# Both MLP slices first in TensorE's step, scores two tiles ahead, and VectorE's pair maximum in mid-step

### What is the reference?

```python
# q, k, v: (2, 8, 576, 64)
scores = (q @ k.T) / sqrt(64)
kth    = 32nd largest of each row
scores = where(scores >= kth, scores, -1e9)
attn   = exp(scores - max); attn /= attn.sum() + 1e-9
x = (attn @ v) as (1152, 512)
h = x @ w_in                      # 512 -> 2048
x = (h * sigmoid(h)) @ w_out      # 2048 -> 512
P = exp(x @ w_gate - max)         # 1152 x 8
repeat 8: P /= P.sum(1) + 1e-9; P /= P.sum(0) + 1e-9; P *= N / E
out = sum over e of P[:, e] * (relu(x @ w1[e]) @ w2[e])   # 512 -> 1024 -> 512
```

### Which lines change?

TensorE now does both slices at the beginning of its step, with the transposition of a new head between them, then the values, the spread sums, the transposed probabilities, and last the scores, of the tile two steps ahead and no longer one. The outputs of the values move to another PSUM bank. VectorE scales the outputs one step later and early in its step, and from the second quarter on takes the maximum of the pairs in the middle of its step. ScalarE copies the scores second in its step, and the head's copies and both high parts have new places. GpSimd makes the low part of some slices ahead of the sum of the pairs.

```diff
@@ TensorE: transpose_probs, weigh_values, spread_sums
                 need(pe, pT_copied, tile)
-                need(pe, o_copied, units_by(tile - 1))
...
                 need(pe, o_copied, unit)
+                pe.wait_ge(kq_ready, heads_by(tile + 5))
...
-                            last = pe.matmul(ps_t[D * j:D * (j + 1), 1, XO:XO + P],
+                            last = pe.matmul(ps_kq[D * j:D * (j + 1), 0, RO:RO + P],
...
-                pe.wait_ge(kq_ready, heads_by(tile + 4))
+                pe.wait_ge(kq_ready, heads_by(tile + 5))
@@ TensorE
             transpose_head(1, 0)
+            scores_of(1)
             for step in STEPS:
                 silu_slice(slice_at(step, 0))
+                transpose_head(head_at(step + 2), units_by(step - 4))
+                silu_slice(slice_at(step, 1))
                 if step < NT + FIRST_SLICE:
-                    keep_clock(ps_m[:, 1, 0:P], 4)
-                if step + 1 < ALL:
-                    scores_of(step + 1)
-                if values_last(step):
-                    silu_slice(slice_at(step, 1))
+                    keep_clock(ps_m[:, 1, 0:P], 10)
                 if 0 <= step - 3 < ALL:
                     weigh_values(step - 3)
-                if 0 <= step - 3 < ALL:
                     spread_sums(step - 3)
-                if not values_last(step):
-                    silu_slice(slice_at(step, 1))
-                if step < NT + FIRST_SLICE:
-                    keep_clock(ps_m[:, 1, 0:P], 6)
                 if 0 <= step - 2 < ALL:
                     transpose_probs(step - 2)
-                transpose_head(head_at(step + 2), units_by(step - 3))
+                if step + 2 < ALL:
+                    scores_of(step + 2)
@@ ScalarE
                     copy_pT(step - 3)
-                g_high(slice_at(step - 1, 0))
+                if step + 1 < ALL:
+                    copy_scores(step + 1)
+                if not low_early(step):
+                    g_high(slice_at(step - 1, 0))
+                g_high(slice_at(step - 1, 1))
                 if step % NT == 3 and NT <= step < ALL + NT:
                     split_output(step // NT - 1, 2)
                 take_slice(slice_at(step, 0))
-                if step + 1 < ALL:
-                    copy_scores(step + 1)
+                copy_kq(head_at(step + 2))
                 if 0 <= step - 3 < ALL:
                     widen_inverse(step - 3)
                 if 0 <= step - 2 < ALL:
                     exp_scores(step - 2)
                 if 0 <= step - 1 < ALL:
                     scale_max(step - 1)
-                g_high(slice_at(step - 1, 1))
+                if 0 <= step - 2 < ALL:
+                    guard_sum(step - 2)
+                take_slice(slice_at(step, 1))
+                if step < ALL + 22:
+                    split_pieces(pieces_at(step, 0))
                 if 0 <= step - 3 < ALL:
                     copy_output(step - 3)
-                if 0 <= step - 2 < ALL:
-                    guard_sum(step - 2)
-                if step < ALL + 22:
-                    split_pieces(pieces_at(step, 0))
                 if 0 <= step - 1 < ALL:
                     penalise(step - 1)
+                if low_early(step + 1):
+                    g_high(slice_at(step, 0))
                 if step < ALL + 22:
                     split_pieces(pieces_at(step, 1))
-                take_slice(slice_at(step, 1))
-                copy_kq(head_at(step + 2))
@@ VectorE
                     invert_sum(step - 3)
+                if 0 <= step - 4 < ALL:
+                    scale_output(step - 4)
...
                     remove_lower(step - 1)
+                if NT <= step + 1 < ALL:
+                    fold(step + 1)
...
-                if step + 1 < ALL:
+                if step + 1 < min(ALL, NT):
                     fold(step + 1)
...
-                if 0 <= step - 3 < ALL:
-                    scale_output(step - 3)
@@ GpSimd
                     lower_scores(step - 2)
-                if NT <= step < ALL:
-                    sum_pairs(step)
                 if low_early(step):
                     g_low(slice_at(step - 1, 0))
                 if NT <= step < ALL:
+                    sum_pairs(step)
                     take_upper(step)
```

More of the change, by code:

```diff
@@ L145, in split_at @@
     return SPLITS.get(step)
-def values_last(step):
-    return step == ALL + 2
 def taken_early(step):
@@ L327, in build @@
         ps_sums = ps_gate[:, LT:LT + E]
-        XO, RO = P, QT
+        RO = QT
         idented, made = sem("idented"), sem("made")
@@ L573, in weigh_values @@
                                 i = 2 * pp + j
-                                last = pe.matmul(ps_t[D * j:D * (j + 1), 1, XO + REST * pp:XO + REST * (pp + 1)],
+                                last = pe.matmul(ps_kq[D * j:D * (j + 1), 0, RO + REST * pp:RO + REST * (pp + 1)],
                                                  v_nat[0:keys_in(c), GROUP * h + i, c, :],
@@ L848, in copy_output @@
                     act.copy(xt_f32[:, 2 * h:2 * h + 2, 2 * P:QT],
-                             ps_t[:, 1, XO:XO + 2 * REST].rearrange("p (c n) -> p c n", c=2)).then_inc(o_copied, 1)
+                             ps_kq[:, 0, RO:RO + 2 * REST].rearrange("p (c n) -> p c n", c=2)).then_inc(o_copied, 1)
                 else:
                     need(act, xt_lo_done, KD * (tile // NT - 1) + h // 2 + 1)
-                    act.copy(xt_f32[:, h // 2, P * r:P * (r + 1)], ps_t[:, 1, XO:XO + P]).then_inc(o_copied, 1)
+                    act.copy(xt_f32[:, h // 2, P * r:P * (r + 1)], ps_kq[:, 0, RO:RO + P]).then_inc(o_copied, 1)
             def split_output(qr, a):
```

### What did one profiled run look like?

How to read it: one execution, slowest core, us unless ns; L and a number is a source line. 1 busy time by engine, 2 the same in 40 slices (tenths; PEclk the granted TensorE clock), 3 DMA queues, 4 the chain that set the end, 5 groups by cost and what they waited for, 6 DMA issues and landing times.

```text
span 1224.7 us, 24996 instructions
## 1 busy us (share of the span) xinstructions
PE 1199.5 (98%) x8335; PEld 1067.0 (87%) x8335; DVE 783.1 (64%) x2340; ACT 551.2 (45%) x1361; POOL 597.3 (49%) x543
## 2 busy tenths in 40 slices
PE   7999999999999999999999999999999999999998
PEld 6788788887887998899899899898898998998997
DVE  7999989989998238867454454454453453453553
ACT  5887777877777354241231332331331322322420
POOL 4777767767767344732623614615515416416310
PEclk9999999999999999999999999999999999999999
DMA  6967463854544632202202202202102101012002
GB/s 171 338 203 297 180 227 111 273 201 154 217 156 199 260 153 70 69 1 69 69 1 69 69 0 69 69 0 69 61 8 69 46 22 69 21 47 69 0 0 77
DMA packets 72943, 130.25 MB, mean 106 GB/s; under 512 B 42016, under 2 KB 42016, under 8 KB 63648
## 3 DMA queue, kind: packets, MB, share of 16 engines
q1 hardware_dynamic: 71648, 128.98, 30.1%
q10 hardware_dynamic: 1216, 0.30, 0.1%
HBM read 110.12 MB, written 19.14 MB: 106 GB/s over the span
## 4 chain that ended last, share of the span: by engine, by line
PE 83%; ACT 5%; DVE 4%; issue 4%; POOL 3%; ACTq 0%; DVEq 0%; POOLq 0%
PE banks L512 24%; PE banks L514 24%; PE banks L513 24%; PE banks L583 3%; PE banks L548 2%; PE banks L669 2%; PE banks L557 2%; POOL g_lo L1393 1%; ACT probs L812 1%; PE banks L574 1%; DVE upper_left L1073 1%; DVE stats L1062 1%; POOL probs L1435 1%; ACT pT L837 1%; PE banks L597 1%
## 5 line engine op out<-in xcount | busy, mean ns | idle before, releaser
L1408 POOL TENSOR_TENSOR w_lo<-wu_raw,w_hi 128x512 fp32r<-128x512 f32 x64 | 82.7, 1304 | 381.1 <-ACT w_hi L915 381.1
L512 PE MATMUL banks<-xo_lo,w_hi 128*128 128x288 f32 x896 | 266.1, 297 | 1.4 <-DVE xo_lo L1163 1.3
L513 PE MATMUL banks<-xo_hi,w_lo 128*128 128x288 f32 x896 | 264.4, 295 | 0.0
L514 PE MATMUL banks<-xo_hi,w_hi 128*128 128x288 f32 x896 | 263.5, 294 | 0.0
L1317 DVE SCALAR_TENSOR_TENSOR x<-banks,plan_e,x 128x512 f32<-128x512 f32 x126 | 94.6, 751 | 239.2 <-PE banks L514 237.9
L512 PE MATMUL banks<-wd_lo,h_hi 128*128 128x512 f32 x576 | 224.9, 390 | 0.0
L514 PE MATMUL banks<-wd_hi,h_hi 128*128 128x512 f32 x576 | 224.5, 390 | 0.0
L513 PE MATMUL banks<-wd_hi,h_lo 128*128 128x512 f32 x576 | 224.4, 390 | 0.0
L1234 DVE TENSOR_TENSOR parts_f<-banks,parts_f 128x288 f32<-128x288 f32 x320 | 145.3, 456 | 73.2 <-PE banks L514 70.6
L987 ACT ACTIVATE h_hi<-parts_f 128x288 fp32r<-128x288 f32 x192 | 84.9, 445 | 236.9 <-DVE parts_f L1234 236.9
L512 PEld LDWEIGHTS banks<-xo_lo,w_hi 128*128 128x128 f32 x896 | 168.0, 187 | 4.3 <-issue 1.7
(11 more groups left out here) (128 smaller groups left out, 2450.6 us busy)
## 6 DMA issues: line engine op xcount, KB each, us to landing
wu_raw<-in_moe_w_dram SPq DMA_DIRECT2D x32, 512.0 KB, 4.0
wd_raw<-in_moe_w_dram SPq DMA_DIRECT2D x32, 512.0 KB, 4.1
wu_hi<-kept_up_hi SPq DMA_DIRECT2D x14, 1024.0 KB, 5.0
wu_lo<-kept_up_lo SPq DMA_DIRECT2D x14, 1024.0 KB, 7.3
wd_hi<-kept_down_hi SPq DMA_DIRECT2D x14, 1024.0 KB, 5.5
wd_lo<-kept_down_lo SPq DMA_DIRECT2D x14, 1024.0 KB, 7.9
q_nat<-in_q_dram SPq DMA_DIRECT2D x60, 72.0 KB, 2.9
wu_raw<-in_moe_w_in_dram SPq DMA_DIRECT2D x8, 512.0 KB, 5.3
```

The costliest lines, as they stand in the source:

```text
L512: pe.matmul(to, a_hi, b_lo, start=first, stop=False, skip_group_check=added)
L513: pe.matmul(to, a_lo, b_hi, start=False, stop=False, skip_group_check=added)
L514: return pe.matmul(to, a_hi, b_hi, start=False, stop=last, skip_group_check=added)
L1408: pool.tensor_tensor(w1_lo[:, i], w1_operand(i), w1_hi[:, i].bitcast(F32), ALU.subtract).then_inc(lo_split["up"], 1)
```

### How fast was the old version?

| what | before |
|---|---|
| median of 3 runs | 1226.57 us |
| profiled execution | 1226.48 us |
| its span | 1224.7 us |
| TensorE busy, share of the span | 1199.5 us, 98% |
| VectorE busy | 783.1 us, 64% |
| ScalarE busy | 551.2 us, 45% |
| GpSimd busy | 597.3 us, 49% |
| VectorE busy, 60 to 110 us | 49.45 of 50 us |

### What happened to the run time?

The edit hardly moved the run time (+0.42%).

| | before | after |
|---|---|---|
| median of 5 runs | 1226.68 us | 1232.35 us |
| ratio to before | | 1.0042, 95% interval 1.003 to 1.0053 |
| span of the profiled execution | 1224.7 us | 1230.2 us |
| first up slice begins | 116.33 us | 119.55 us |
| first up slice of the last quarter begins | 410.06 us | 416.42 us |

The last four rows are of one profiled execution each, and executions of the kernel before differ by up to 2.3 us. The start alone can differ by 2 us: in the profiled execution of the kernel before the fifth penalty begins at 36.27 us, in one of the same kernel with a spare fourth buffer (1228.54 us) at 38.32 us, in the changed kernel at 36.86 us. So a part of the 3.2 us before the first slice can be such spread.

A forecast was written before the change was run, and what follows sets the result against it. TensorE was taken as the bound from the second quarter on, VectorE before; 6.5 us of waits plus 4 us of entries less 4 us for the loop gave 6.5 us, so 1220 us, 8 in 10 between 1213 and 1229 us.

The forecast's parts named there:

- The named waits of TensorE go, 6.5 us: From 110 to 400 us, TensorE's waits for copied probabilities and half those for g's low part go, gaining about 6.5 us.
- Two slices side by side save entries, 4 us: On TensorE, some 25 slice entries of about 0.1 us, with exits costing nearly as much, disappear: about 4 us gained.
- A tighter loop, take back 4 us: Penalty, subtraction, copy and the rest of VectorE's step make a 5.3 us loop, near TensorE's 5.4 us; costs 4 us.
- The first quarter should not move: Up to 110 us VectorE is the bound and keeps its order, so this stretch should keep its time.
- The way to the other side, at 1231 us: ScalarE's tanh and high parts behind the copy lengthen 18 two-up-slice steps by 0.5 us: about 1231 us; chance of slower 0.21.

### Why the forecast of faster was wrong

**The main cause.** The change puts ScalarE's copy of a new score tile second in its step, right behind the penalty of the tile whose buffer the copy overwrites. GpSimd must first subtract that penalty, 1.43 us, and ScalarE stands still meanwhile, 0.9 us on average in 67 of 72 tiles, 59.4 us in all against 5.8 us before. All that ScalarE does for TensorE, the exponential above all, queues behind. With a fourth score buffer, and every order of the change kept, the wait vanishes and the kernel takes 1220.0 us: 12.3 us less than the changed kernel. The same buffer in the kernel before changes nothing (1226.6 us against 1227.7 us, ratio 0.9995, interval 0.9985 to 1.0004). So the slowdown is that wait, made by the new order together with three buffers. Of the 12 us, 2.8 us lie before the first slice (119.55 us against 116.72 us) and 9.3 us in the stage from there to the last quarter's first slice (296.9 us against 287.6 us). In that stage 8.2 of the 9.3 us are gone from just ahead of TensorE's transposed probabilities, which need the exponential.

**"The named waits of TensorE go, 6.5 us": right.** From 110 to 420 us they were 4.5 us for the copied probabilities and 4.1 us for the low parts of g; the changed kernel has none of the first and 1.0 us of the second, 7.6 us less. The gain could not be seen because in the same time 6.5 us of waits for the exponential, in 19 places, took their room. With the wait for the buffer gone, none of those are left there.

**"Two slices side by side save entries, 4 us": wrong in sign.** The count was right: between the first slice and the last quarter's first, TensorE goes into a slice 93 times before the change and 68 times after. But I looked only at the edges of slices and not at the neighbours that the new order makes elsewhere. TensorE's timeline before the change, from the spread sums (L597, the inverse row sums, transposed) through a slice and the transposed probabilities (L557) to the next slice:

```profile
280.41 0.33 PE L597 MATMUL banks<-ident,inverse 128*128 128x128 f32 x1
280.51 0.37 PE L512 MATMUL banks<-xt_lo,wu_hi 128*128 128x288 f32 x1
...
282.18 0.71 PE L557 MATMUL banks<-ident,probs 128*128 128x128 f32 x5
282.64 0.38 PE L512 MATMUL banks<-xt_lo,wu_hi 128*128 128x288 f32 x1
```

and after it, from the spread sums (L592) through the transposed probabilities (L551) and the scores (L543) to a slice:

```profile
277.46 0.33 PE L592 MATMUL banks<-ident,inverse 128*128 128x128 f32 x1
277.63 0.71 PE L551 MATMUL banks<-ident,probs 128*128 128x128 f32 x5
278.27 0.76 PE L543 MATMUL banks<-kT,qT 64*128 64x288 f32 x4
278.95 0.41 PE L507 MATMUL banks<-xt_lo,wu_hi 128*128 128x288 f32 x1
```

Five transpositions take 0.46 us to the next start when a slice follows, and 0.64 us when scores follow; the spread sum takes 0.10 us ahead of a slice and 0.17 us ahead of transpositions. A pair of slices saves little: at their shortest 3.30 to 3.35 us for two side by side, against 1.76 us ahead of scores and 1.67 us ahead of transpositions for two apart. Summed over the stage from the first slice to the last quarter's first, with each group of products (by kind, number, and the kind that follows) at its shortest start-to-start interval in the three traces before, after and with the fourth buffer, the order before comes to 276.3 us and the new one to 280.8 us: an estimate of 4.5 us lost where I had 4 us gained. If the kind ahead is told apart too, the estimate is 3.3 us; the sign stays. No run isolates this. What the stage takes beyond those sums, TensorE's waits large and small, is 17.5 us before, 16.1 us after and 6.8 us with the fourth buffer. By this estimate, what the change wins without its new wait comes from waits, including many that are too short to be listed, and not from entries.

**"A tighter loop, take back 4 us": the step that failed.** The parts were the right ones, penalty, subtraction and copy, and the wait for the older tile was seen. I closed the loop through VectorE's maximum in mid-step, put it at 5.3 us, held it against TensorE's busy time in a mean step, 5.4 us, and priced it at 4 us. The wait costs 12.3 us. Two things were wrong. The loop that binds does not run through the maximum: with that back at the end of VectorE's step the kernel takes 1232.1 us against 1232.4 us, though VectorE's 15.7 us of waiting for the copy fell to 1.0 us. It lies on ScalarE, which in a step read from the changed kernel's trace (at 283 us) went from one penalty to the next in 5.24 us, 1.01 us of them standing, with no wait for VectorE at its end (the kth value had come 0.3 us before, so a loop through VectorE's search is close behind).

And the mean step was the wrong measure. The loop's length was nearly right, 5.3 us against 5.24 us, but TensorE's steps are unequal. Held step by step against the same order with the fourth buffer, that step takes it 5.10 us with the wait and 4.67 us without; steps of 6.3 us and more lose nothing. The price is paid in 22 of the 48 steps from the first slice on, all of them under 5.5 us without the wait, 0.2 to 0.6 us each and 9.2 us together, and in the first quarter, where I had put it at nothing.

Of the 12 us between forecast and measurement about 8 lie in this term, and some 3.5 us in the gains: I had 10.5 us of them, and the kernel with the fourth buffer gained 7 us. That this kernel lands on the forecast's 1220 us is chance, since two errors of 3 to 4 us cancel there.

**"The first quarter should not move": wrong.** In the profiled executions it gave 3.2 us, of which 0.6 us are there by the fifth penalty and can be spread: the start alone differed by 2.05 us between two executions, of the kernel before and of the same with a fourth buffer that it has no use for. VectorE keeps its order there, but ScalarE's new order holds for all quarters, and its wait for the subtraction rose from 2.4 us to 10.9 us between 20 and 116 us. With the fourth buffer the first slice begins at 116.72 us, against 119.55 us in the changed kernel and 116.33 us before.

**The way to the other side, at 1231 us, was close in time and in good part right.** It had the tanh and the high parts behind the copy make 18 steps with two up slices 0.5 us longer, and the loop stop TensorE in others too. Held against the same order with a fourth buffer, 11 of the 17 steps with two up slices are 0.4 to 0.6 us longer (5.4 us together), those without weighted values in them; the other 6, which have values, lose nothing. Six steps with one up slice lose 0.43 us each and five with a single down slice 0.2 to 0.3 us. It did not have the loss in the first quarter, where there are no slices: ScalarE stands in nearly every step. Putting the copy behind the high parts and the tanh again, with three buffers and the maximum at the end, gave only 2.8 us back (1229.3 us), since the copy then waits for TensorE's slice by way of the tanh: 34.9 us of ScalarE's time, beside 14.2 us for the subtraction.

The Trainium skill, page "Perfetto Trace Analysis", section "Optimization Strategy", says that the same gap repeated over a stretch can mean that there isn't enough memory for the next tile, by the count of buffers. By that rule, this trace agrees: 0.9 us on average before the score copy, in 67 of 72 tiles, and one more buffer removed it. The page looks for the gap on the engine that should be saturated; here it lay on ScalarE, 45% busy.

### What carries over to other kernels?

When an operation moves forward in an engine's order, ask what frees its output buffer, and whether the engine itself started that just before; if so, its wait is the other engine's latency less what stands between, here 0.9 us on average of 1.43 us, however idle the engine is on average. Price an in-order engine's round as its work plus its waits between two starts of the same operation, and compare it with the bottleneck's steps one by one and not with their mean: 5.24 us for the round against 4.67 us for TensorE in a step that lost 0.43 us, and against 6.3 us in others, which lost nothing. A new order and a buffer may be worth something only together: the buffer alone gave nothing, the order alone lost 5.7 us, both gained 7 us.

### What did the runs show of the hardware?

The time from a group of small products to the next start on TensorE depends on what follows: 0.46 us for five 128x128 transpositions ahead of a slice, 0.64 us ahead of scores. A single 128x128 product takes 0.10 us ahead of a slice and 0.17 us ahead of transpositions. I had expected such costs only at the edges of slices.
